# Batch 0 loaded in three parts, a first feed-forward step with other engines at work, and router logits turned by transposes

### Which function is being tuned?

```python
scores = q @ k.T / sqrt(64)      # heads 0-3: window of 32; heads 4-7: every 4th key of 128 back
x = softmax(masked scores) @ v   # -> [2304, 512]
do_compute = x @ w_skip > 0
logits = x @ w_gate              # 8 experts, the largest is taken
y = gate * (relu(x @ w1[e]) @ w2[e]);  x = x + y where do_compute
out = (sigmoid(x @ w_gate2) * (x @ w_val2)) @ w_out    # 512 -> 1536 -> 512
```

### What was edited?

Three places are changed. (1) Queries and keys of batch 0 are laid out and loaded in parts of three tiles, values in two parts that come in between; batch 1 comes in two parts. GpSimd's second clearing of the value tile waits until VectorE has made the masks. (2) The logits are turned by transposes, one of 128 tokens each (two for the five tiles of the last batch, whose unused half is cleared to zero), and all parts land side by side in PSUM; VectorE adds them with two reductions. (3) In the first feed-forward steps ScalarE takes four of the six x tiles in place of three, does its first sigmoid earlier and its conversion for p4 later; VectorE makes T4N and the low parts for p7, of h and of the weights of step 2 in another order.

```diff
+ACT_TAKES = 4
...
-FIRST_TILES = 3
+PARTS = ((0, 3), (3, 6), (6, 9))
+V_PARTS = ((0, 2), (2, 5))
...
+WIDE = 2 * (E + 1)
+
+
+def at_logits(t):
+
+    at = WIDE * (t if t < HALF_TILE else 2 * t - HALF_TILE)
+    return slice(at, at + WIDE)
...
+def at_tile(t, h, n):
+
+    t0, t1 = next(part for part in PARTS if part[0] <= t < part[1])
+    at = (HPK * t0 + h * (t1 - t0) + t - t0) * n
+    return slice(at, at + n)
...
+def values_of(t):
+
+    block = t // 2 + t % 2
+    return next(i for i, (n0, n1) in enumerate(V_PARTS) if n0 <= block < n1)
...
+            def load_part(b, t0, t1, signal):
+                q_cols, k_cols = slice(HPK * QT * t0, HPK * QT * t1), slice(HPK * KT * t0, HPK * KT * t1)
+                sp.dma_start(q_sb[b][:, q_cols], qT[b, :, q_cols]).then_inc(signal, 16)
+                sp.dma_start(k_sb[b][:, k_cols], kT[b, :, k_cols]).then_inc(signal, 16)
+
+            def load_v_part(b, n0, n1, signal):
+                cols = slice(HEADS * HD * n0, HEADS * HD * n1)
+                sp.dma_start(v_raw[b][:].rearrange("p n c -> p (n c)")[:, cols], v[b, :, cols]).then_inc(signal, 16)
+
+            load_part(0, *PARTS[0], part_in[0])
+            load_part(0, *PARTS[1], part_in[1])
+            load_v_part(0, *V_PARTS[0], v_part_in[0])
+            load_part(0, *PARTS[2], part_in[2])
+            load_v_part(0, *V_PARTS[1], v_part_in[1])
+            load_part(1, 0, PARTS[-1][0], second_in[0])
+            load_v_part(1, *V_PARTS[0], second_v_in[0])
+            load_part(1, *PARTS[-1], second_in[1])
+            load_v_part(1, *V_PARTS[1], second_v_in[1])
...
             g.memset(v_one[:, :, :, HD:HD + 1], 1.0).then_inc(ones_set, 1)
             pool.wait_ge(ones_set, 1)
+            pool.wait_ge(mask_chain, MASK_STEPS)
             g.memset(v_one[0:P - KT, 1:NT:2], 0.0).then_inc(ones_set, 1)
...
             sums_high(1)
-            for u in range(SUB):
+            for u in range(SUB // 2):
+                first_high(u)
+            act.wait_ge(plain_done[0], 1)
+            a.activation(sig[:, 0], prod[0][:, 0:HB], ACT.Sigmoid).then_inc(plain_sig, 1)
+            for u in range(SUB // 2, SUB):
                 first_high(u)
             act.wait_ge(first_lo, 1)
             take_x(0, out_ps[0])
             act.wait_ge(first_lo, 3)
             take_x(2, out_ps[2])
-            act.wait_ge(plain_done[0], 1)
-            a.activation(sig[:, 0], prod[0][:, 0:HB], ACT.Sigmoid).then_inc(plain_sig, 1)
             act.wait_ge(first_lo, 7)
             take_x(4, out_ps[4])
+            act.wait_ge(first_lo, 9)
+            act.wait_ge(gathers_over, 1)
+            take_x(5, out_ps[5])
             act.wait_ge(plain_done[2], 1)
             a.activation(sig[:, 1], prod[0][:, 0:HB], ACT.Sigmoid).then_inc(plain_sig, 1)
             x_high(0, "p6")
             x_high(0, "p5")
             x_high(0, "p7")
-            x_high(0, "p4")
 
             for g in range(1, STEPS2 + LAG):
                 p, f = pair_of(g)
                     act.wait_ge(u2_ready, g - 1)
                     act.wait_ge(gate1_ready, g - 1)
                     a.activation(p1_sb[:], prod[(g + 1) % 2][:, 0:HB], ACT.Copy).then_inc(p1_copied, 1)
+                if g == 1:
+                    x_high(0, "p4")
...
+            dve.wait_ge(pT_done, CREDIT + STEPS)
+            v_.memset(logits_t[:, TOK:TOK + LATE_TOK % P], 0.0).then_inc(second_cleared, 1)
...
             dve.wait_ge(logits_done, 1)
-
-            logits = L_ps[:, 0:TT * (E + 1)].rearrange("p (t e) -> p t e", t=TT)
+            own = L_ps[:, 0:WIDE * HALF_TILE].rearrange("p (t k e) -> p t e k", k=2, e=E + 1)
+            both = L_ps[:, WIDE * HALF_TILE:WIDE * (2 * TT - HALF_TILE)].rearrange("p (t k e) -> p t e k", k=4, e=E + 1)
+            v_.reduce_sum(logits_sb[:, 0:HALF_TILE], own, AX_X).then_inc(logits_summed, 1)
+            v_.reduce_sum(logits_sb[:, HALF_TILE:], both, AX_X).then_inc(logits_summed, 1)
+            dve.wait_ge(logits_summed, 2)
+
+            logits = logits_sb[:]
             l8 = logits[:, :, 0:E]
...
             take_first(1)
             take_first(3)
-            take_first(5)
             dve.wait_ge(plain_sig, 1)
             dve.wait_ge(plain_done[1], 1)
             v_.tensor_tensor(val[:, 0], sig[:, 0], prod[1][:, 0:HB], ALU.mult).then_inc(plain_h, 1)
-            dve.wait_ge(xs_dve, SUB // 2)
-            dve.wait_ge(xs_act, SUB // 2)
+            dve.wait_ge(xs_dve, SUB - ACT_TAKES)
+            dve.wait_ge(xs_act, ACT_TAKES)
             v_.tensor_tensor(xs[:, T1], xs[:, B12], xs[:, B11], ALU.subtract).then_inc(first_sums, 1)
             dve.wait_ge(first_sums, 1)
             v_.tensor_tensor(xs[:, T2], xs[:, B22], xs[:, T1], ALU.subtract).then_inc(first_sums, 1)
             dve.wait_ge(plain_sig, 2)
             dve.wait_ge(plain_done[3], 1)
             v_.tensor_tensor(val[:, 1], sig[:, 1], prod[1][:, 0:HB], ALU.mult).then_inc(h_mult_ready, 1)
-            dve.wait_ge(first_sums, 2)
-            v_.tensor_tensor(xs[:, T4N], xs[:, B21], xs[:, T2], ALU.subtract).then_inc(first_sums, 1)
             x_low(0, "p5")
-            x_low(0, "p7")
+
+            def last_first_sum():
+                dve.wait_ge(first_sums, 2)
+                v_.tensor_tensor(xs[:, T4N], xs[:, B21], xs[:, T2], ALU.subtract).then_inc(first_sums, 1)
+
+            def h_low(g):
+                dve.wait_ge(h_hi_ready, g)
+                v_.tensor_tensor(h_lo[(g - 1) % 2][:], val[:].rearrange("p k t -> p (k t)"), h_hi[(g - 1) % 2][:].bitcast(F32),
+                                 ALU.subtract).then_inc(h_lo_ready, 1)
+
             for g in range(1, STEPS2 + 1):
                 p, f = pair_of(g)
                 turns, turned = split_turns(g), f == 0 and 1 <= p < PAIRS
                     dve.wait_ge(u3_ready, g - 1)
                     dve.wait_ge(w5_ready, g - 1)
                     v_.tensor_tensor(u2[:], p1_sb[:], prod[g % 2][:, 0:HB], ALU.add).then_inc(u2_ready, 1)
-                dve.wait_ge(h_hi_ready, g)
-                v_.tensor_tensor(h_lo[(g - 1) % 2][:], val[:].rearrange("p k t -> p (k t)"), h_hi[(g - 1) % 2][:].bitcast(F32),
-                                 ALU.subtract).then_inc(h_lo_ready, 1)
+                if g == 1:
+                    last_first_sum()
+                else:
+                    h_low(g)
                 if g == STEPS2:
                     break
                 dve.wait_ge(made["p2"], g)
                 if turned:
                     x_low(p, "p7")
                     x_low(p, "p3")
-                elif g + 1 < STEPS2:
+                elif 1 < g < STEPS2 - 1:
                     raw_low(g + 1)
                 if g == 1:
+                    x_low(0, "p7")
+                    h_low(1)
                     x_low(0, "p4")
...
                 v_.tensor_tensor(u3[:], u2[:], prod[(g + 1) % 2][:, 0:HB], ALU.add).then_inc(u3_ready, 1)
                 if turned:
                     x_low(p, "p4")
+                    raw_low(g + 1)
+                elif g == 1:
                     raw_low(g + 1)
                 elif turns:
...
-                    pe.wait_ge(first_qk_in, 32)
-                if s == FIRST_TILES:
-                    pe.wait_ge(rest_qk_in, 32)
-                if b >= 1 and t == 0:
+                if b == 0:
+                    for n, (t0, t1) in enumerate(PARTS):
+                        if t == t0:
+                            pe.wait_ge(part_in[n], 32)
+                elif b == 1 and t in (0, PARTS[-1][0]):
+                    pe.wait_ge(second_in[t > 0], 32)
+                elif b >= 2 and t == 0:
                     pe.wait_ge(qk_in[b], 32)
                 pe.wait_ge(max_ready, CREDIT + s + 1 - 2)
...
             def transpose_logits(g):
                 pe.wait_ge(logits_t_copied, copied(g))
+                pe.wait_ge(second_cleared, 1)
                 for t in TURNED[g]:
-                    own = slice(t * (E + 1), (t + 1) * (E + 1))
-                    early = min(P, max(0, LATE_TOK - t * P))
-                    if early:
-                        last = mm(L_ps[0:early, own], logits_t[:, t * P:t * P + early], both_parts[:], start=True, stop=True)
-                    if early < P:
-                        mm(L_ps[early:P, own], logits_t[:, t * P + early:(t + 1) * P], both_parts[:], start=True, stop=False)
-                        q0 = t * P + early - LATE_TOK
-                        last = mm(L_ps[early:P, own], logits_t[:, TOK + q0:TOK + q0 + P - early], both_parts[:], start=False, stop=True)
+                    last = nc.tensor.transpose(L_ps[:, at_logits(t)], logits_t[:, t * P:(t + 1) * P], ident[0:WIDE, 0:WIDE])
+                    if t >= HALF_TILE:
+                        at = at_logits(t).start + WIDE
+                        q = TOK + (t - HALF_TILE) * P
+                        last = nc.tensor.transpose(L_ps[:, at:at + WIDE], logits_t[:, q:q + P], ident[0:WIDE, 0:WIDE])
                 return last
...
```

(59 more changed lines are left out.)

### What did one profiled run look like?

The page is one execution under the profiler, slowest core; times in us unless marked ns, Lnnn a source line. Parts: engine busy times, 40 slices in busy tenths (PEclk is TensorE's granted clock), DMA queues, the critical chain, the costliest instruction groups (busy, mean ns, idle before and its releaser), DMA issues. The chain is left out here.

```text
span 715.4 us, 14098 instructions
## 1 busy us (share of the span) xinstructions
PE 687.6 (96%) x4870; PEld 619.2 (87%) x4871; DVE 448.8 (63%) x976; ACT 311.5 (44%) x577; POOL 342.8 (48%) x360
## 2 busy tenths in 40 slices
PE   5999888999999999999999999999999999999997
PEld 4777677989989988899999988999999989999996
DVE  6788656554454655955556797555557976656552
ACT  4788542332133343534434455334344653333333
POOL 5545303432322233455454976464649774645531
PEclk9999995999999999999999999999999999999999
DMA  9996894784365906102110134020102141111002
GB/s 364 371 344 205 270 346 120 253 331 173 140 268 212 349 10 218 57 29 60 30 60 31 59 119 147 31 60 30 60 30 60 30 141 37 59 31 60 30 1 88
DMA packets 41271, 94.97 MB, mean 133 GB/s; under 512 B 5732, under 2 KB 14948, under 8 KB 39936
## 3 DMA queue, kind: packets, MB, share of 16 engines
q1 hardware_dynamic: 38272, 86.81, 34.8%
q0 software_dynamic: 2944, 7.45, 3.0%
HBM read 84.56 MB, written 12.32 MB: 135 GB/s over the span
## 5 line engine op out<-in xcount | busy, mean ns | idle before, releaser
L1626 PE MATMUL prod<-xs_hi,ab_hi 128*128 128x384 f32 x490 | 167.8, 342 | 3.4 <-DVE sig L1384 1.6
L1627 PE MATMUL prod<-xs_hi,ab_lo 128*128 128x384 f32 x490 | 165.4, 337 | 0.0
L1631 PE MATMUL prod<-xs_lo,ab_hi 128*128 128x384 f32 x490 | 126.0, 337 | 0.0
L807 POOL TENSOR_TENSOR w<-u,p_sb 128x384 f32<-128x384 f32 x35 | 36.0, 1029 | 160.3 <-issue 152.4
L1626 PEld LDWEIGHTS prod<-xs_hi,ab_hi 128*128 128x128 f32 x490 | 92.0, 188 | 19.1 <-ACT p_sb L985 5.0
L1627 PEld LDWEIGHTS prod<-xs_hi,ab_lo 128*128 128x128 f32 x490 | 91.9, 188 | 8.8
L1631 PEld LDWEIGHTS prod<-xs_lo,ab_hi 128*128 128x128 f32 x490 | 88.9, 188 | 0.0
L1655 PE MATMUL out_ps<-o_hi,h_lo 128*128 128x512 f32 x216 | 85.7, 397 | 0.0
L1654 PE MATMUL out_ps<-o_lo,h_hi 128*128 128x512 f32 x216 | 85.6, 396 | 0.0
L1653 PE MATMUL out_ps<-o_hi,h_hi 128*128 128x512 f32 x216 | 85.3, 395 | 0.0
L1595 PEld LDWEIGHTS H_ps<-xgT,w_sb 128*128 128x128 f32 x704 | 83.0, 197 | 1.7 <-DVE xgT L1226 0.9
(11 more groups left out here) (234 smaller groups left out, 1327.6 us busy)
## 6 DMA issues: line engine op xcount, KB each, us to landing
w_sb<-w_dram SPq DMA_DIRECT2D x32, 512.0 KB, 5.7
w_raw<-w_dram SPq DMA_DIRECT2D x32, 512.0 KB, 6.4
ab<-gv_dram SPq DMA_DIRECT2D x36, 384.0 KB, 3.0
k_sb<-kT_dram SPq DMA_DIRECT2D x3, 1728.0 KB, 9.8
ab<-gv_dram SPq DMA_DIRECT2D x36, 128.0 KB, 3.1
xb<-x_rows SPq DMA_DIRECT2D x18, 256.0 KB, 4.6
out_dram<-o_sb SPq DMA_DIRECT2D x18, 256.0 KB, 2.1
v_raw<-v_dram SPq DMA_DIRECT2D x3, 1280.0 KB, 9.1
```

The lines of the kernel that those rows point to most:

```text
L807: g_.tensor_tensor(w5[:], u2[:], p5_sb[:], ALU.add).then_inc(w5_ready, 1)
L1626: mm(dst[:, 0:HB], ab_hi[at][:, w, c], xs_hi[:, x - 1, c], start=(c == 0), stop=False)
L1627: mm(dst[:, 0:HB], ab_lo[at][:, w, c], xs_hi[:, x - 1, c], start=False, stop=False)
L1631: last = mm(dst[:, 0:HB], ab_hi[at][:, w, c], xs_lo[:, x - 1, c], start=False, stop=(c == 1))
```

### How long did it take before?

| | before |
|---|---|
| time, median of 3 runs | 716.24 us (715.5 to 719.72) |
| the profiled execution: time, span | 717.15 us, 715.4 us |
| granted TensorE clock, mean of the span | 0.988 |
| busy: PE, PE weight load | 687.6 us (96%), 619.2 us (87%) |
| busy: DVE, ACT, POOL | 448.8 us (63%), 311.5 us (44%), 342.8 us (48%) |
| data moved | 94.97 MB, mean 133 GB/s |

### Faster or slower?

The edit saved 0.62% of the run time.

| | before | after |
|---|---|---|
| time, median | 716.27 us (11 runs, 714.76 to 719.72) | 712.64 us (11 runs, 709.32 to 716.18) |
| ratio, 95% interval | | 0.9938 [0.9915, 0.9961] |
| the profiled execution: time, span | 717.15 us, 715.4 us | 716.18 us, 714.5 us |
| granted TensorE clock, mean of the span | 0.988 | 0.983 |
| busy: PE, PE weight load | 687.6 us (96%), 619.2 us (87%) | 686.2 us (96%), 618.0 us (86%) |

What follows compares the result with a forecast made beforehand. The prediction took TensorE, busy 96% of the span, as the bound, so only its few gaps could be won. Start 1.7 + router 0.7 + feed-forward 0.8 = 3.2 us gave 713.0 us, range 710.5 to 715.7 us.

Steps and rivals of the forecast that it cites:

- the router: End of the router, logits turned by transposes: 1.4 us gained, 0.7 us given back to VectorE's reductions, net 0.7 us.
- the other two terms: Start of the kernel, counted at 1.7 us, and first feed-forward steps, counted at 0.8 us.
- the last group of small matmuls: Router, from 99.52 to 102.11 us: 24 short matmul records become eleven transposes taking 1.2 us, a gain of 1.4 us.
- VectorE's two sums: Router, wait of 2.14 us after the last logits: two reductions come into it, so 0.7 us goes back.
- The start: Batch 0 loads: the fourth tile's 2.02 us wait for keys goes, values still land in time; 1.7 us gained.
- The feed-forward term: First feed-forward steps: TensorE's waits of 0.62 and 0.81 us fall; 0.8 of the 1.43 us counted as gain.
- The strongest way to a slower kernel: Feed-forward and start: T4N delays ScalarE, p3 waits 2 us more, late values undo the start's gain; about 717.5 us.

### Why was the prediction right, and where only its sum was?

Predicted were 713.0 us (710.5 to 715.7), measured 712.64 us. That the sum came out so close was luck: the router brought far more than its term, the other two terms brought less than theirs.

**The main cause is the router.** With the logits turned by transposes alone the kernel took 712.76 us against 717.54 us, a ratio of 0.9941 [0.9918, 0.9964], as much as the whole change (0.9938). The prediction gave it 0.7 us: 1.4 us from the last group of small matmuls, less 0.7 us for VectorE's two sums. The second number was right (the wait for the choice of the expert grew from 2.14 to 2.83 us). The first was mis-sized by the step that looked at the last group only. The three earlier groups, each behind a wait for ScalarE's copies, had been left out as if the waits hid them; but a wait for data ends when the data come, and the work behind it is still to be done. Each of them gave 0.63 us in the trace, 1.9 us together, and the last group 1.75 us instead of 1.4, since the estimate took the price of a small matmul, 0.11 us, for a transpose too. The trace's sum is 1.9 + 1.75 - 0.69 = 2.96 us, and from the end of attention to the choice of the expert it measures 28.81 us before and 25.85 us after. When every transpose was issued twice, the stretch grew by 1.43 us, 0.06 us apiece, the early groups' included, which shows that all of them lie on the path.

Both the number of instructions and their price count: with 46 transposes, nearly as many as the 48 records before, the groups were still 2.2 us shorter, so of the 3.65 us that they lost 1.43 came from fewer instructions and the rest from cheaper ones.

The runs give the router 4.2 us (2.6 to 5.9); the 2.96 us of the trace lie within that and need nothing more to explain them. In three of four profiled executions with the old router the granted clock fell to 0.50 between its last groups, and the stretch took 30.3 to 30.6 us instead of 28.8; in none of the four with transposes did it fall there. If the timed runs did so as often, that would be 3/4 of 1.6 us, or 1.2 us on average (an estimate from these traces). Whether it counts in the end was not shown: in three of the four with transposes the clock fell behind the last group instead, and the tables and experts that follow took 161.2 to 164.0 us whichever router stood before them. Why the old form loses the clock was not tested. The Trainium skill, page "TensorE: Matmul & The Clock Gate", section "Part 1: The HAM clock gate", says that the lower clock is the default state and that activity releases it; the trace agrees only in part, with 1.00 in most busy stretches and 0.50 behind waits of 1.73 and 1.81 us, but 1.00 behind one of 1.78 us, and in the old router the clock fell in a stretch of 2 us in which TensorE was busy throughout.

**The start was right in its mechanism and stays open in its size.** The prediction saw the wait of 2.02 us for keys go, values still in time, and 1.7 us kept, since the steps behind are bound by TensorE. The wait went, and the faster clock came sooner as well, so that the step at the middle of batch 1 (the 15th) was 4.2 us ahead in the profile after. But behind that step's scores TensorE then waits, 1.47 us in the profile after and 1.73 us with the loads in parts alone, for nothing that the trace names, and in two of three profiled executions with the new loads the clock fell to 0.50 behind it. With the loads alone the kernel took 716.61 us against 717.54 us, 0.9987 [0.9971, 1.0004], so 0.9 us and at most 2.1, and nothing at all is not ruled out. The traces say the same: attention ended at 73.30, 73.35 and 76.83 us with the new loads, at 73.73 to 75.44 us in the five traces with the old ones. On top of the router they moved the ratio from 0.9941 to 0.9920, within both intervals. What that wait waits for was not shown. It stands at the same instruction with the old loads (1.53 us in three of five traces, 0.53 and 0.16 us in the others, with the clock at 1.00 behind it), so the new loads do not make it, but they may lengthen it. In each of the seven waits of 0.53 to 1.73 us at this place a queue that carries instructions moved one or two blocks of 8 KB, in the one of 0.16 us none; whether TensorE waited for them was not tested.

**The feed-forward term was wrong: 0.8 us were counted, none came.** With these steps changed alone the ratio was 1.0003 [0.9981, 1.0024], which by itself leaves room for 0.8 us; but from the first plain product to the first down product the trace took 21.15 us, where five traces with the old steps took 20.93 to 20.96 us. The step that failed was to add up TensorE's waits of 0.62 and 0.81 us as if each could be won. They are slack of one chain: VectorE works without a pause, but for 0.51 us, from the second gated product of step 0 to the second gate sum of step 1, and that time sets step 1. It was 7.66 us before and 8.49 us in the new order, which undoes the 0.6 us won ahead of it by one x tile less. The prediction did name the wait that replaced the two: one of the seven products of a step, p3, stands behind ScalarE's copy of p5, and ScalarE is held up by T4N, a sum that VectorE makes for the operand of p4. It came, with 1.18 us. But taking it away gained nothing: with ScalarE's conversion for p4 moved behind that copy the wait was gone, and the stretch still took 8.53 us, with a wait of 1.35 us for VectorE one product later. There one of VectorE's conversions took 1.74 us in place of 0.95; without that the stretch would be 7.74 us (an estimate), no less than before the change.

**The strongest way to a slower kernel did not come.** The kernel would have taken 717.5 us if values came late and p3 waited 2 us more. No value product waited for its values, and p3's wait only replaced others.

The times of the whole change spread over 7 us, those of before over 5, and the slower runs tend to have the lower clock: of 11 runs of the whole change the three with a mean granted clock of 0.982 or 0.983 took 714.9 to 716.2 us, the two at 0.990 took 709.3 and 711.9 us, though those between do not follow it (711.3 us at 0.985, 714.6 us at 0.987). In the profile after, the clock fell after a wait of 1.81 us for the third x tile and took back, together with that wait, the 3.7 us that are lost between the last expert and the first down product; with the feed-forward part left out a wait of 1.78 us for the same tile left the clock at 1.00.

### What carries over to other kernels?

Work that stands behind a wait is on the path as much as work at the end of a stage: when an instruction gets cheaper, count all its places, not the last group. Waits of the bottleneck engine in one step can all be slack of a single chain on another engine; add up that engine's busy and idle time from one fixed point to the next before you count any of them as a gain. Small float32 matmuls that only turn data can be replaced by transposes whose parts another engine adds once; here that gained 3.65 us and cost 0.69 us. A gain in one stage of one profile may be gone a stage later: compare several traces of either kind before you keep its number.

### What did the runs show of the hardware?

- A float32 matmul of 18x128 by 18x9 stands in the trace as two records of 0.11 to 0.12 us each; a float32 transpose of the same 18x128 tile, with more columns out, is one record, 0.06 us when added to the group.
- VectorE's subtraction of two SBUF tiles of 128x768 took 0.95 us alone, 1.32 us where it ran beside two of GpSimd's sums of two SBUF tiles (of 1.08 and 1.72 us), and 1.74 us where it began beside one (of 1.55 us); in the profile of before it kept its 0.95 us beside such a sum, which took 1.53 us. The Trainium skill, page "GPSIMD Engine Reference", section "1. Specifications", says that GpSimd shares its SBUF interfaces with VectorE and contends with VectorE instructions that have two SBUF inputs; the trace agrees in two of these three places, and VectorE's sum of an SBUF and a PSUM tile kept its 0.54 us beside GpSimd.
- Equal waits do not have equal prices on TensorE: after 1.81 us of waiting the clock was at 0.50 for some 7 us, after 1.78 us at the same place in another execution it stayed at 1.00.
